# Inner layer of the last token chunk by seven block products for each pair of weight blocks

### What is the reference?

```python
# first MLP: w_in 512 x 2048, w_out 2048 x 512
h = x @ w_in
g = h * (1.0 / (1.0 + np.exp(-h)))
x = g @ w_out
# second MLP: w_in 512 x 1024, w_out 1024 x 512
h = x @ w_in
e = np.exp(h - np.max(h, axis=-1, keepdims=True))
solu = h * e / (np.sum(e, axis=-1, keepdims=True) + 1e-09)
mu = np.mean(solu, axis=-1, keepdims=True)
var = np.mean((solu - mu) ** 2, axis=-1, keepdims=True)
out = ((solu - mu) / np.sqrt(var + 1e-06) * g_ln) @ w_out
```

### What was edited?

The inner layer of the last chunk is computed for pairs of 128-row blocks and the two halves of the tokens by seven products of half the inner dimension (Winograd's form), instead of eight. The sums of x and of the weights that this takes are formed on VectorE and GpSimd, all parts are split in the kernel from `w1_in`, and three of each pair's products are kept by ScalarE and added on VectorE. Units of a pair run as "P", groups of outer units as "B". The chunk's operands lie in other places, so that the loads of the second MLP's weights stand at other points of the queue; its output weights are scaled by `g_ln` on ScalarE in the copy that makes their high part, and no longer on VectorE. The diff, cut:

```diff
+NPAIR3 = NF1 // 2
+LAST = [("P", 0), ("P", 1), ("P", 2), ("B", 0), ("P", 3), ("P", 4), ("B", 1), ("P", 5), ("P", 6), ("B", 2), ("P", 7), ("B", 3)]
+PRODUCTS3 = [(S2, T2, 2), (A11, B11, 0), (S1, T1, 1), (S3, T3, 2), (A12, B21, 0), (S4, B22, 1), (A22, T4, 2)]
+L6, L1, L5, L7, L2, L3, L4 = range(7)
+SETS3 = ((0, 1, 2), (3, 4, 5))
...
+        def h3_source(p, q):
+            a, b, c = SETS3[p % 2]
+            return (bank[a][:, 0:CHL], kept3[:, 4], bank[b][:, 0:CHL], bank[c][:, 0:CHL])[q]
...
+            def load_set(p, after):
+                if after is not None:
+                    sp.wait_ge(l_done, 7 * (after + 1))
+                s = WSET[p]
+                raw = w3_raw[s][:, 0:4].rearrange("p a k n -> p (a k n)")
+                sp.dma_start(raw, w1_in[:, 2 * p:2 * p + 2].rearrange("p j k n -> p (j k n)")).then_inc(w3_in[s], 16)
...
-            load_w(NM * NC + NW - 1)
-            sp.wait_ge(x_done, len(PARTS) * NP)
-            sp.wait_ge(xc_split, KC * NC + 2 * KC)
+            sp.wait_ge(yb_done, B3)
+            load_set(2, None)
+            load_set(4, 0)
+            load_set(3, 1)
+            sp.wait_ge(l_done, 21)
             for b, k, f in ((B11, 0, 0), (T1, 0, 1), (B21, 1, 0), (B22, 1, 1)):
-                sp.dma_start(w2_in_raw[:, b], w2_in[:, HK * k:HK * (k + 1), 512 * f:512 * (f + 1)]).then_inc(w2i_in, 16)
+                sp.dma_start(w2_in_raw[b][:], w2_in[:, HK * k:HK * (k + 1), 512 * f:512 * (f + 1)]).then_inc(w2i_in, 16)
             sp.dma_start(gln[:], g_ln).then_inc(gln_in, 16)
-            sp.wait_ge(yb_done, B3)
-            sp.dma_start(w2_out_raw[:], w2_out).then_inc(w2o_in, 16)
-            for unit in range(NM * NC + NW, NM * (NC + 1)):
-                load_w(unit)
+            for n in range(4, 8):
+                load_last(n)
+            load_set(5, 3)
+            load_set(6, 4)
+            for n in range(8, 12):
+                load_last(n)
+            load_set(7, 5)
+            for n in range(12, 16):
+                load_last(n)
+            sp.wait_ge(l_done, 7 * NPAIR3)
+            for j in range(0, NF2, 2):
+                sp.dma_start(xs_raw[:, W2_OUT_SLOTS[j // 2], 0:2 * DM], w2_out[:, j:j + 2].rearrange("p j n -> p (j n)"))\
+                    .then_inc(w2o_in, 16)
...
+            def sum_w3(p):
+                s = WSET[p]
+                a11, a12, a21, a22, s1, s2, s3, s4 = [w3_raw[s][:, n] for n in range(8)]
+                pool.wait_ge(w3_in[s], set_loads(p))
+                pool.tensor_tensor(s1, a21, a22, ALU.add).then_inc(w3_sum, 1)
+                pool.tensor_tensor(s3, a11, a21, ALU.subtract).then_inc(w3_sum, 1)
+                pool.wait_ge(w3_sum, 4 * p + 1)
+                pool.tensor_tensor(s2, s1, a11, ALU.subtract).then_inc(w3_sum, 1)
+                pool.wait_ge(w3_sum, 4 * p + 3)
+                pool.tensor_tensor(s4, a12, s2, ALU.subtract).then_inc(w3_sum, 1)
+            def xs_low(b):
+                pool.wait_ge(xs_hi_done, XS_ORDER.index(b) + 1)
+                first, half = {B21: (HK, 0), B22: (HK, 1)}[b]
+                pool.tensor_tensor(xs_lo[b], x3_part(first, half), xs_hi[b].bitcast(F32), ALU.subtract).then_inc(xsb_split, 1)
...
+                else:
+                    y_low(0, 0)
+                    y_low(0, 1)
                     sum_y(0)
-                    y_low(0)
...
+            def xs_high(b):
+                if b < T1:
+                    first, half = {B11: (0, 0), B21: (HK, 0), B22: (HK, 1)}[b]
+                    act.wait_ge(x_done, len(PARTS) * NP)
+                    act.activation(xs_hi[b], x3_part(first, half), ACT.Copy).then_inc(xs_hi_done, 1)
+                else:
+                    act.wait_ge(xs_sum_done, b - T1 + 1)
+                    act.activation(xs_hi[b], xs_sum[b], ACT.Copy).then_inc(xs_hi_done, 1)
+            def w3_high(p):
+                s = WSET[p]
+                act.wait_ge(w3_in[s], set_loads(p))
+                act.activation(w3_hi[s][:, A11:A12 + 1], w3_raw[s][:, 0:2], ACT.Copy).then_inc(w3_hi_done, 1)
+                act.wait_ge(w3_sum, 4 * p + 4)
+                act.activation(w3_hi[s][:, A22:S4 + 1], w3_raw[s][:, 3:8], ACT.Copy).then_inc(w3_hi_done, 1)
+            def keep3(p, product):
+                act.wait_ge(l_done, 7 * p + product + 1)
+                if p:
+                    act.wait_ge(l_added, 3 * p - (product == L6))
+                act.activation(kept3[:, product], bank[SETS3[p % 2][PRODUCTS3[product][2]]][:, 0:CHL], ACT.Copy).then_inc(l_kept, 1)
...
             def w2o_high(j):
-                act.wait_ge(w2o_scaled, j + 1)
-                act.activation(w2_out_hi[:, j], w2_out_raw[:, j], ACT.Copy).then_inc(w2o_hi, 1)
+                act.wait_ge(gln_in, 16)
+                act.wait_ge(w2o_in, 16 * (NF2 // 2))
+                act.activation(w2_out_hi[:, j], w2_out_raw[j], ACT.Copy, scale=gln[:, j:j + 1]).then_inc(w2o_hi, 1)
...
+            late = None
+            for kind, n in LAST:
+                if late is not None:
+                    g_high(h3_index(late, 2))
+                if kind == "P":
+                    keep3(n, L6)
+                    keep3(n, L1)
+                if late is not None:
+                    g_high(h3_index(late, 3))
+                    late = None
+                if kind == "P":
+                    keep3(n, L5)
+                    if n == NPAIR3 - 1:
+                        w2i_high(W2_ORDER[W2_FIRST])
+                    tanh(h3_index(n, 0))
+                    tanh(h3_index(n, 1))
+                    g_high(h3_index(n, 0))
+                    tanh(h3_index(n, 2))
+                    g_high(h3_index(n, 1))
+                    tanh(h3_index(n, 3))
+                    if n == 0:
+                        w3_high(2)
+                    late = n
+                elif n == 0:
+                    for i in range(2 * KC):
+                        first_y3(i)
+                        if i == 1:
+                            w3_high(3)
+                        if i == 4:
+                            w3_high(4)
+                elif n == 1:
+                    w3_high(5)
+                    w3_high(6)
+                elif n == 2:
+                    w3_high(7)
+                    for b in W2_ORDER[:W2_FIRST]:
+                        w2i_high(b)
+                else:
+                    y_high(0, 0)
+                    y_high(0, 1)
+                    for b in W2_ORDER[W2_FIRST + 1:]:
+                        w2i_high(b)
+                    for j in range(NF2 // 2):
+                        w2o_high(j)
+                    y_high(0, 2)
+                    for j in range(NF2 // 2, NF2):
+                        w2o_high(j)
...
+            def xs_add():
+                dve.wait_ge(x_done, len(PARTS) * NP)
+                dve.tensor_tensor(xs_sum[T1], x3_part(0, 1), x3_part(0, 0), ALU.subtract).then_inc(xs_sum_done, 1)
+                dve.wait_ge(xs_sum_done, 1)
+                dve.tensor_tensor(xs_sum[T2], x3_part(HK, 1), xs_sum[T1], ALU.subtract).then_inc(xs_sum_done, 1)
+                dve.tensor_tensor(xs_sum[T3], x3_part(HK, 1), x3_part(0, 1), ALU.subtract).then_inc(xs_sum_done, 1)
+                dve.wait_ge(xs_sum_done, 2)
+                dve.tensor_tensor(xs_sum[T4], x3_part(HK, 0), xs_sum[T2], ALU.subtract).then_inc(xs_sum_done, 1)
+            def xs_low(b):
+                dve.wait_ge(xs_hi_done, XS_ORDER.index(b) + 1)
+                dve.wait_ge(xs_sum_done, 4)
+                dve.tensor_tensor(xs_lo[b], x3_part(0, 0) if b == B11 else xs_sum[b], xs_hi[b].bitcast(F32), ALU.subtract).then_inc(xst_split, 1)
+            def w3_low(p):
+                s = WSET[p]
+                dve.wait_ge(w3_sum, 4 * p + 4)
+                dve.wait_ge(w3_hi_done, 2 * p + 1)
+                dve.tensor_tensor(w3_lo[s][:, 0:2], w3_raw[s][:, 0:2], w3_hi[s][:, A11:A12 + 1].bitcast(F32), ALU.subtract)\
+                    .then_inc(w3_split, 1)
+                dve.wait_ge(w3_hi_done, 2 * p + 2)
+                dve.tensor_tensor(w3_lo[s][:, 3:8], w3_raw[s][:, 3:8], w3_hi[s][:, A22:S4 + 1].bitcast(F32), ALU.subtract)\
+                    .then_inc(w3_split, 1)
+            def sum3(p, other):
+                dve.wait_ge(l_kept, 3 * p + (3 if other == L5 else 2))
+                dve.tensor_tensor(kept3[:, other], kept3[:, other], kept3[:, L1], ALU.add).then_inc(l_sum, 1)
+            def add3(p, q):
+                a, b, c = [bank[x][:, 0:CHL] for x in SETS3[p % 2]]
+                if q == 1:
+                    dve.wait_ge(l_done, 7 * p + L7 + 1)
+                    dve.wait_ge(l_sum, 2 * p + 1)
+                    dve.tensor_tensor(kept3[:, 4], c, kept3[:, L5], ALU.add).then_inc(l_added, 1)
+                elif q == 2:
+                    dve.wait_ge(l_done, 7 * p + L3 + 1)
+                    dve.wait_ge(l_sum, 2 * p + 2)
+                    dve.tensor_tensor(b, b, kept3[:, L6], ALU.add).then_inc(l_added, 1)
+                else:
```

(198 more changed lines are left out.)

283 lines of the change are left out of this document (171 added, 112 removed).

### Where does the old version spend its time?

How to read it: one execution, slowest core, us unless ns; L and a number is a source line. 1 busy time by engine, 2 the same in 40 slices (tenths; PEclk the granted TensorE clock), 3 DMA queues, 4 the chain that set the end, 5 groups by cost and what they waited for, 6 DMA issues and landing times.

```text
span 827.2 us, 12894 instructions
## 1 busy us (share of the span) xinstructions
PE 799.7 (97%) x4466; PEld 682.2 (82%) x4466; DVE 536.9 (65%) x1016; ACT 436.6 (53%) x953; POOL 439.8 (53%) x455
## 2 busy tenths in 40 slices
PE   5888899999999999999999999999999999999998
PEld 3666788888888888878888889999999888888886
DVE  6889685786965857777675342144439677766673
ACT  5889676665655646656555234325135444444431
POOL 6898477767754546456454314173535545545510
PEclk8889999999999999999999999999999999999999
DMA  6622348668575455364543458333300000000001
GB/s 162 176 80 63 107 163 284 201 213 270 174 255 186 136 186 171 108 205 146 170 144 128 153 156 314 130 123 132 119 22 0 26 26 27 22 17 26 26 13 51
DMA packets 68431, 105.71 MB, mean 128 GB/s; under 512 B 29072, under 2 KB 40336, under 8 KB 68240
## 3 DMA queue, kind: packets, MB, share of 16 engines
q1 hardware_dynamic: 68064, 104.85, 38.7%
q10 hardware_dynamic: 304, 0.05, 0.0%
HBM read 83.38 MB, written 21.50 MB: 127 GB/s over the span
## 4 chain that ended last, share of the span: by engine, by line
PE 87%; DVE 7%; POOL 2%; ACT 1%; issue 1%; SPq 1%; DMA 1%; POOLq 0%; DVEq 0%; ACTq 0%
PE banks L1577 23%; PE banks L1589 22%; PE banks L1732 11%; PE banks L1659 10%; PE banks L1553 6%; PE banks L1526 5%; PE banks L1477 4%; PE banks L1719 2%; DVE pt_lo L1212 2%; PE banks L1483 1%; PE banks L1543 1%; DVE neg_max L1194 1%; POOL prob L740 1%; DMA q_raw<-in_q_t 1%; DVE phi L1161 1%
## 5 line engine op out<-in xcount | busy, mean ns | idle before, releaser
L1589 PE MATMUL banks<-g_hi,wr 128*128 128x512 f32 (+1 forms) x640 | 196.0, 375 | 0.4 <-POOL g_lo L758 0.4
L1589 PEld LDWEIGHTS banks<-g_hi,wr 128*128 128x128 f32 x640 | 118.5, 188 | 15.2 <-POOL g_lo L758 0.8
L1577 PE MATMUL banks<-xc_hi,wr 128*128 128x512 f32 x384 | 130.6, 401 | 0.0
L740 POOL TENSOR_SCALAR prob<-prob,inv_sum,gate_all 128x576 f32<-128x576 f32 (+2 forms) x144 | 106.4, 749 | 40.5 <-DVE inv_sum L1205 40.4
L758 POOL TENSOR_TENSOR g_lo<-gu,g_hi 128x512 fp32r<-128x512 f32 x48 | 63.6, 1326 | 117.5 <-ACT g_hi L936 117.4
L1589 PE MATMUL banks<-g_lo,wr 128*128 128x512 f32 (+1 forms) x320 | 117.6, 367 | 0.0
L894 ACT ACTIVATE pt_hi<-banks 128x512 fp32r<-128x512 f32 x144 | 71.6, 519 | 50.5 <-PE banks L1526 49.0
L1212 DVE TENSOR_TENSOR pt_lo<-banks,pt_hi 128x512 fp32r<-128x512 f32 x144 | 81.7, 585 | 8.0 <-ACT pt_hi L894 7.0
L887 ACT ACTIVATE prob<-banks,neg_max 128x576 f32<-128x576 f32 (+2 forms) x144 | 78.1, 549 | 14.0 <-DVE neg_max L1194 10.3
L1577 PEld LDWEIGHTS banks<-xc_hi,wr 128*128 128x128 f32 x384 | 72.2, 188 | 14.2
L1526 PE MATMUL banks<-ident,prob 128*128 128x128 f32 x400 | 65.4, 287 | 10.7 <-DVE pt_lo L1212 7.2
(11 more groups left out here) (146 smaller groups left out, 1878.5 us busy)
## 6 DMA issues: line engine op xcount, KB each, us to landing
wr<-split_w SPq DMA_DIRECT2D x96, 512.0 KB, 3.5
split_w<-wr SPq DMA_DIRECT2D x32, 512.0 KB, 4.6
k_raw<-in_k_t SPq DMA_DIRECT2D x16, 288.0 KB, 3.1
out<-o SPq DMA_DIRECT2D x18, 256.0 KB, 2.0
q_raw<-in_q_t SPq DMA_DIRECT2D x16, 256.0 KB, 2.8
vm_raw<-in_v_main SPq DMA_DIRECT2D x16, 256.0 KB, 3.4
wr_raw<-in_w_in SPq DMA_DIRECT2D x16, 256.0 KB, 4.0
wr_raw<-in_w_out SPq DMA_DIRECT2D x16, 256.0 KB, 4.0
```

Source lines behind the costliest of these rows:

```text
L740: pool.tensor_scalar(pr, pr, inv_sum[i % 2][:, columns(t, h)], gate, ALU.mult, ALU.mult).then_inc(prob_done, 1)
L1577: mm = pe.matmul(out_bank, w[:, a, k], x[:, k], start=(i == 0), stop=(i == 3 * KC - 1))
L1589: mm = pe.matmul(out_bank, w[:, a, k], g, start=(i == 0), stop=(i == 11))
```

### How long did it take before?

| | us |
|---|---|
| time, median of 3 runs (lowest, highest) | 829.32 (827.06, 830.76) |
| the profiled execution's own time | 829.01 |
| its span in the trace | 827.2 |
| TensorE busy with matmuls | 799.7 (97%) |
| VectorE, ScalarE, GpSimd busy | 536.9, 436.6, 439.8 |
| first matmul of the last chunk starts at | 489.8 |
| first matmul of the second MLP starts at | 610.58 |
| mean granted clock of TensorE, share of full speed | 0.988 |

### What did the forecast say?

The prediction took the path around the change to be TensorE alone: 829.3 us before, less 8.3 us of matmuls, plus about 3.5 us of losses, gave 824.5 us, range 820.5 to 829.

### What happened to the run time?

The kernel after takes 836.69 us (median of 4, 835.12 to 839.41), the one before 828.4 us beside it (827.06 to 830.76): the ratio is 1.01, 95% interval 1.0064 to 1.0137. That is 1% slower, clear of the noise, where 824.5 us was forecast.

The account below looks back on a forecast made before the run.

Parts of the forecast that it names:

- 48 matmuls fewer, 8.3 us on the path: Last chunk's inner layer: 336 matmuls instead of 384 at 0.1733 us each, saving 8.3 us, all on the path.
- 9 to 10 us of preparation between attention's end and the first product, 0 to 1 us lost: Before the last chunk: sums, high and low parts need 9 to 10 of 10.6 us; 0 to 1 us lost.
- 1 to 2 us lost in the pairs: Inner-layer pairs: products wait for ScalarE to keep earlier ones; slack near 1 us; 1 to 2 us lost in all.
- 0 to 3.5 us at the second MLP: Before second MLP: late output-weight load, 17 us with following work against about 14 us of matmuls; 0 to 3.5 us lost.
- The strongest way to the other side, 834 us: Every pair waits about 1 us and the weight load is late: 8 + 5 us lost, 834 us; chance of slower 0.11.

Follow-up runs that it names:

- weight sums first: Against the kernel after: GpSimd forms the second pair's weight sums ahead of the low parts of two x blocks; 835.46 us, ratio to before 1.0078.
- spare work that held TensorE: Kernel after with GpSimd's front operations shrunk, unread spare subtractions standing ahead of two small low parts that TensorE waited for; 837.93 us, ratio to before 1.0111.

### Why was the prediction wrong?

**The main cause.** The inner layer of the last chunk now runs as eight pairs of weight blocks, each seven products of six matmuls instead of eight. That saves 8.3 us of matmuls, but TensorE lost about 17 us, nearly all of it to waits for operands and to the low clock behind one of these waits. VectorE and GpSimd form the sums and low parts just ahead of TensorE, and where both work on SBUF they take turns, so that their times add up instead of overlapping: 768 elements on VectorE took 0.96 us alone and 1.5 to 1.9 us beside GpSimd, 1280 elements 1.49 and 3.12 us. TensorE waited 12.3 us where it had waited 0.4 us, and ran 18 matmuls at 1.2 GHz for the most part behind a wait of 3.08 us, 2.9 us more; the other 2 us or so were not followed up. With GpSimd's added work left out at the front (the stretch from the end of attention into the first pairs) the kernel took 830.5 us, and in the whole last chunk 828.8 us, against 836.7 us: that work, with its turns and the waits for its results, is the whole slowdown and about half of the 17 us. With the front's work left out and spare work in its place that nothing waited for, it took 834.5 us: of the 6.2 us at the front, between 2 and 4 are the turns themselves, with what they make TensorE wait.

**48 matmuls fewer, 8.3 us on the path: right.** Two pairs that wait for nothing took 14.56 us for 84 matmuls, 0.1733 us each, as before.

**9 to 10 us of preparation between attention's end and the first product, 0 to 1 us lost: wrong, the step that failed first.** From the last outer units of the third chunk to the first product TensorE took 15.17 us, 3.5 us more than before. The operations were the right ones, but each was given the time that it has alone, and the two engines' work was laid side by side. As one engine's work, by the times that they have alone, it is some 16 us (an estimate: about 8 us of VectorE's operations on SBUF, 8 us of GpSimd's), against 11.7 us there before. In that stretch the kernel before couldn't show it: VectorE was busy for 4.87 us of the 11.7 us and GpSimd for 1.29 us, so that they hardly met. But its trace shows it further on, where VectorE splits the second MLP's weights. The same operation took 1.22 us alone and 2.33 us beside one of GpSimd's:

```profile
587.07 2.39 POOL L840 TENSOR_TENSOR y_lo<-y_raw,y_hi 128x1024 fp32r<-128x1024 f32 x1
...
588.22 2.33 DVE L1352 TENSOR_TENSOR w_in_lo<-w_in_raw,w_in_hi 128x1024 fp32r<-128x1024 f32 x1
...
611.10 1.22 DVE L1352 TENSOR_TENSOR w_in_lo<-w_in_raw,w_in_hi 128x1024 fp32r<-128x1024 f32 x1
```

After, both engines are full at the front:

```profile
477.16:492.30 15.14, 11.89 (x50) 8.65 (x49) 14.86 (x14) 8.71 (x13) 13.75 (x8) 1.00 0.52 174
```

(Window, us, then busy us and instructions of TensorE, its weight loads, VectorE 14.86, ScalarE, GpSimd 13.75, and granted clock, DMA share, GB/s.) The page "SBUF — State Buffer" of the Trainium skill, section "SBUF: two separate sides", has the rule: a VectorE operation with two inputs in SBUF and a GpSimd operation that reads SBUF contend for a shared pair of ports; the one that starts first holds it for its whole length, and the other one waits. The trace agrees, with 0.96 us alone and up to 1.91 us beside GpSimd. VectorE operations with one input in PSUM kept their 0.69 us beside GpSimd.

**1 to 2 us lost in the pairs, by ScalarE's copies of kept products, which stand behind its last work for the pair before (the tail): wrong in size, and for most of it in its mechanism.** The inner layer lost 9.0 us. The copies did hold the second pair, as forecast, but only for 0.69 us; the fourth and fifth pairs, where that tail lies in the same way, lost nothing. The first pair lost most: ScalarE works in order and stood for 8.59 us before the high part of the second pair's weights, which waited for GpSimd's sums, with the copies that TensorE needed behind it. With those sums ahead of two low parts on GpSimd the kernel still took 835.5 us: the wait moved to VectorE's addition three products on, 2.78 us.

**The half clock: missing.** The sum had no term for it. TensorE's granted clock was 0.50 behind the wait of 3.08 us, and that took 2.9 us, nearly as much as the wait itself.

**0 to 3.5 us at the second MLP, as the load of its output weights comes late: the size nearly, the reason half.** The last outer units and the first token pair lost 4.5 us. The load's path did end last before the wait of 2.13 us, as forecast, but GpSimd's sums and low parts of the first token pair, whose place is free only when the last inner product is done, ended close beside it: with ScalarE's copy of these sums moved ahead of the output weights the wait shrank by 0.4 us and the time stayed at 836.6 us. With GpSimd's part left out as well it went. Another 1.6 us, for the second token pair's sums, weren't seen: they start when the first pair's products end, and only two outer units (24 matmuls) lie between, where there had been six (72).

**The strongest way to the other side, 834 us, was near in time by luck:** it had every pair wait about 1 us and the load come late, and not every pair waited, and the load alone wasn't the limit.

Open: with GpSimd's added work left out in the whole last chunk, 7.3 us of the saving are still missing. Some 2 us lie at the sixth pair, where VectorE's low parts take turns with GpSimd's sums of the second MLP's weights, 2 at the end and 2 in the first three pairs; which of these could be had back wasn't tried.

### What carries over to other kernels?

Before matmuls are traded for sums and splits, add up VectorE's and GpSimd's work on SBUF in the stretch ahead of the matmuls as if one engine did it, and hold it against the time there is. What kept its time beside GpSimd here was VectorE's work with an input in PSUM (0.69 us for 512 elements) and ScalarE's (1.26 us for a copy of 1280). A wait of TensorE of 2 to 3 us may have to be paid twice, as the 3.08 us were here.

### What did the runs show of the hardware that was not expected?

- VectorE and GpSimd take turns operation by operation, and the longer the other's operation, the longer the wait: 512 elements on VectorE took 0.69 us alone and 2.87 us behind one of 1024 elements on GpSimd (2.39 us). GpSimd is held up as well: 1024 elements took 2.4 to 3.5 us, 256 elements 0.73 to 2.08 us.
- TensorE's granted clock fell to 0.50, the lower of its two levels (1.2 GHz), behind waits of 3.08 us (after) and 2.78 us (weight sums first), for 6 to 7 us in the first of these, and windows behind the wait of 3.22 us (spare work) showed 0.61 and 0.54. A wait of 2.13 us before the second MLP's second product left it at 1.00 in the kernel after and was followed by 0.59 and 0.56 with GpSimd's front work left out, and by 0.50 with spare work that held TensorE, with the same matmuls around it; what decides between the two wasn't found. The page "TensorE: Matmul & The Clock Gate" of the Trainium skill, in its Part 1, says that the clock follows how busy the engine has just been and that half is its state of rest; the trace agrees, with 0.50 behind the long waits and 1.00 in the unbroken pairs.
- A GpSimd operation of 16 elements took 0.22 us alone and up to 1.46 us beside VectorE.
